# Block-causal attention in front of two feed-forward layers: scores of two heads in the row halves of the array, and a new order of steps

### Which function is being tuned?

```python
B, H, S, D = q.shape                      # 4, 8, 576, 64
scores = 1.0 / np.sqrt(D) * np.matmul(q, k.transpose(0, 1, 3, 2))
mask = (pos[:, None] // 64) >= (pos[None, :] // 64)
scores = np.where(mask, scores, -1000000000.0)
scores = scores - np.max(scores, axis=-1, keepdims=True)
attn = np.exp(scores)
attn = attn / (np.sum(attn, axis=-1, keepdims=True) + 1e-09)
attn_out = np.matmul(attn, v)
x = attn_out.transpose(0, 2, 1, 3).reshape(B * S, H * D)
x = moe(x)        # top 1 of 8 experts, d 512, f 1024, some tokens skipped
out = feed_forward(x)                     # 512 -> 2048 -> 512
```

### What does the change do?

The high and the low parts of a pair lie in two tensors, `qk_hi` and `qk_lo`, with head h in its own 64 partitions, and the DMAs that swapped halves are gone. The scores of both heads are issued in turn, each on 64 rows of the array and into a bank of its own, in three passes (high by high, high by low, low by high). The nine units become four steps: query tiles 0 and 1 of both heads, tile 2 of both, tile 3 of both, and the joint tile. The joint tile uses query tensors `both_hi` and `both_lo` that are zero where the heads cross. The transposes have two ring banks instead of three, and the score banks are two pairs. GpSimd splits both heads in one instruction. The value products stand in the first step of the next pair, the row products in its third.

```diff
...
-        RING = [bank[7], bank[3], bank[4]]
+        RING = [bank[0], bank[7]]
...
+        TILES_OF = [[0, 1], [2], [3], [FULL]]
+        EXPS_OF = [2 * len(t) for t in TILES_OF[:JOINT]] + [1]
...
             def load_step(n, par, more=True):
-                swap_high(n + 1, 1 - par, 0)
                 if more:
                     sp.wait_ge(qk_tr, QC * n + QC)
-                    load_half(n + 3, 0, 1 - par)
-                swap_low(n + 1, 1 - par, 0)
-                if more:
-                    load_half(n + 3, 1, 1 - par)
+                    load_qk(n + 3, 1 - par)
                 sp.wait_ge(pv_done, 2 * n)
...
             def split_pair(n, par, second=False):
                 pool.wait_ge(qk_evac, QC * n)
                 if not second:
...
+                    pool.wait_ge(s_done, STEPS_IN * (n - 1))
+                src = raw_t[:, par]
+                pool.tensor_tensor(qk_hi[:, par], src, zero_c[:].to_broadcast([P, 2 * S]), ALU.add).then_inc(hi_done, 1)
+                pool.wait_ge(hi_done, n)
+                pool.tensor_tensor(qk_lo[:, par], src, qk_hi[:, par].bitcast(F32), ALU.subtract).then_inc(lo_done, 1)
+                pool.wait_ge(lo_done, n)
+                both_tails(n, par)
+            pool.wait_ge(first_lo, 2)
+            both_tails(0, 0)
...
+            def scores(s, n, par, first=False):
+                if isinstance(n, int) and n == 0:
+                    pe.wait_ge(first_lo, 2)
                 else:
...
+                    pe.wait_ge(lo_done, n)
+                if first:
+                    if s == 1:
+                        pe.wait_ge(qk_evac, QC)
+                else:
+                    pe.wait_ge(p_done, exps_before(n, s - 1) if s >= 2 else exps_before(n - 1, s + 3))
+                if s == JOINT:
+                    pe.wait_ge(both_done, 4 * n + 4)
+                    for z in range(2):
+                        keys = slice(S + S // 2 * z, S + S // 2 * z + S // 2)
+                        for q, k in ((both_hi, qk_hi), (both_hi, qk_lo), (both_lo, qk_hi)):
+                            last = pe.matmul(score_bank(s, z)[:, 0:S // 2], q[:, par, :], k[:, par, keys],
+                                             start=k is qk_hi and q is both_hi, stop=q is both_lo)
+                else:
+                    for i in TILES_OF[s]:
+                        for q, k in ((qk_hi, qk_hi), (qk_hi, qk_lo), (qk_lo, qk_hi)):
+                            for h in range(2):
+                                pe.matmul(score_bank(s, h)[:, score_at(i):score_at(i) + keys_of(i)],
+                                          q[own(h), par, P * i:P * i + P], k[own(h), par, S:S + keys_of(i)],
+                                          start=i == TILES_OF[s][0] and q is k, stop=False, skip_group_check=True)
+                    for h in range(2):
+                        if s == 0:
+                            to = score_bank(s, h).rearrange("p (t c) -> p t c", c=2 * P)[:, :, HALF:P]
+                            ones = mask_r[own(h), :].rearrange("p (t c) -> p t c", t=2)
+                        else:
+                            to = score_bank(s, h)[:, keys_of(i) - HALF:keys_of(i)]
+                            ones = mask_r[own(h), 0:HALF]
+                        last = pe.matmul(to, mask_l[own(h), :], ones, start=False, stop=True, skip_group_check=True)
                 last.then_inc(s_done, 1)
...
+            def probs_t(s, h, n):
+                pe.wait_ge(p_done, exps_before(n, s + 1) if s == JOINT else exps_before(n, s, h + 1))
+                t = RING[(h + (s == 2)) % 2]
+                src = probs(s, h)
+                if s == JOINT:
+                    t, tiles = ring_banks, range(QT)
+                else:
+                    tiles = [score_at(i) // P + j for i in TILES_OF[s] for j in range(i + 1)]
+                for j in tiles:
+                    last = pe.transpose(t[:, P * j:P * j + P], src[:, P * j:P * j + P], ident[:])
                 last.then_inc(pt_tr, 1)
...
+            def probs_v(n, par, units):
+                if 0 in units:
+                    pe.wait_ge(v_loaded, 48 * n + 48)
+                    pe.wait_ge(pt_evac, TURNS * n + TURNS - 1)
+                    pe.wait_ge(head_part_done, n + 1)
+                for unit in units:
                     for h in range(2):
                         last = pe.matmul(O_MAIN[HALF * h:HALF * h + HALF, P * unit:MAIN], v_nat[:, unit, h, :],
-                                         p_t[:, h, unit, P * unit:MAIN], start=unit == 0, stop=unit == FULL - 1)
-                last.then_inc(pv_done, 1)
-                pe.wait_ge(pt_evac, UNITS * n + UNITS)
+                                         p_t[:, par, h, unit, P * unit:MAIN], start=unit == 0, stop=unit == FULL - 1)
+                if FULL - 1 in units:
+                    last.then_inc(pv_done, 1)
+            def probs_v_tail(n):
+                pe.wait_ge(pt_evac, TURNS * n + TURNS)
                 for j in range(QT):
                     for h in range(2):
                         last = pe.matmul(O_TAIL[HALF * h:HALF * h + HALF, 0:TAIL], v_nat[:, j, h, :],
                 last.then_inc(x_tr, 1)
             def pair(n, par, first=False, last=False):
...
+                pe.wait_ge(first_lo, 2) if first else pe.wait_ge(pt_evac, TURNS * n)
+                probs_t(0, 0, n)
+                if turns(n):
+                    qk_chunk(0, n + 2, par, RING[1][:, 3 * P:])
+                probs_t(0, 1, n)
+                scores(2, n, par)
+                if not first:
+                    probs_v(n - 1, 1 - par, range(FULL))
+                    probs_v_tail(n - 1)
+                pe.wait_ge(pt_evac, TURNS * n + 2)
+                probs_t(1, 0, n)
+                if turns(n):
+                    pe.wait_ge(qk_evac, QC * n + QC + 1)
+                probs_t(1, 1, n)
+                scores(JOINT, n, par)
+                pe.wait_ge(pt_evac, TURNS * n + 3)
+                if turns(n):
+                    qk_chunk(1, n + 2, par, RING[0])
+                pe.wait_ge(pt_evac, TURNS * n + 4)
+                probs_t(2, 0, n)
+                if turns(n):
+                    pe.wait_ge(qk_evac, QC * n + QC + 2)
+                probs_t(2, 1, n)
+                if not last:
+                    scores(0, n + 1, 1 - par)
+                if not first:
+                    to_rows(n - 1)
+                if turns(n):
+                    pe.wait_ge(pt_evac, TURNS * n + 5)
+                    qk_chunk(2, n + 2, par, RING[1])
+                pe.wait_ge(pt_evac, TURNS * n + 6)
+                if turns(n):
+                    pe.wait_ge(qk_evac, QC * n + QC + 3)
+                probs_t(JOINT, 0, n)
+                if not last:
+                    scores(1, n + 1, 1 - par)
...
+                    act.copy(k_to[:, 0:MAIN], t[:, 0:MAIN]).then_inc(qk_evac, 1)
+            def exps(s, n, par, first):
+                act.wait_ge(max_done, MAXIMA * n + s + 1)
+                for h in range(1 if s == JOINT else 2):
+                    if s >= 2:
+                        act.wait_ge(pt_tr, turns_before(n, s - 2, h + 1))
+                    elif not first:
+                        act.wait_ge(pt_tr, turns_before(n, 0) if s == 1 else turns_before(n - 1, 2, h + 1))
+                    for i in TILES_OF[s]:
+                        at, keys = score_at(i), keys_of(i)
+                        to = probs(s, h)[:, at:at + keys]
+                        if s == JOINT:
+                            to, src = to.rearrange("p (z c) -> p z c", z=2), joint_scores()
+                        else:
+                            src = score_bank(s, h)[:, at:at + keys]
+                        act.activation(to, src, ACT.Exp, bias=neg_max[:, i, h:h + 1],
+                                       accum_out=row_sum[:, par, i, h, 0:1]).then_inc(p_done, 1)
...
             def pair(n, par, first=False, last=False):
...
+                exps(1, n, par, first)
+                if turns(n):
+                    act.wait_ge(pt_evac, TURNS * n + 2)
+                    qk_out(0, n + 2, par, RING[1][:, 3 * P:])
+                if not first:
+                    o_out(n - 1)
+                exps(2, n, par, first)
+                if turns(n):
+                    qk_out(1, n + 2, par, RING[0])
+                exps(JOINT, n, par, first)
+                if turns(n):
+                    qk_out(2, n + 2, par, RING[1])
+                if not last:
+                    exps(0, n + 1, 1 - par, False)
...
+            def maxima(s, n):
+                dve.wait_ge(s_done, STEPS_IN * n + s + 1)
+                heads = score_banks[s % 2][:].rearrange("p (h c) -> p h c", h=2)
+                for i in TILES_OF[s]:
+                    if s == JOINT:
+                        last = dve.reduce_max(neg_max[:, i, 0:1], joint_scores(), AX.XY, negate=True)
+                    else:
+                        at = score_at(i)
```

(157 more changed lines are left out.)

144 lines of the change are left out of this document (43 added, 101 removed).

### What did one profiled run look like?

One profiled execution on the slowest core, in us unless ns is written; L12 is line 12 of the kernel. 1 busy time (PEld: TensorE's weight loads), 2 busy tenths in 40 slices (PEclk: granted clock), 3 DMA queues, 4 the chain that ended last, 5 costly groups with the idle time before them and its releaser, 6 DMA issues.

```text
span 843.4 us, 15166 instructions
## 1 busy us (share of the span) xinstructions
PE 800.3 (95%) x5137; PEld 700.7 (83%) x5138; DVE 445.8 (53%) x934; ACT 257.4 (31%) x621; POOL 259.1 (31%) x191
## 2 busy tenths in 40 slices
PE   6899999999579999999589999999999999999997
PEld 4677787786479899998579899989989999999996
DVE  4578778778856243244565643434443434444332
ACT  5465665565423322133211121121111112112111
POOL 7778778773012151104278910010000001000000
PEclk9899999999879999999979999999999999999999
DMA  7788888874829757068433220010002002001001
GB/s 159 189 203 235 235 213 227 231 206 123 287 78 326 251 158 247 31 215 303 158 91 100 63 75 0 0 42 33 0 0 75 0 0 75 0 0 38 1 1 38
DMA packets 94474, 99.16 MB, mean 118 GB/s; under 512 B 63984, under 2 KB 65136, under 8 KB 93936
## 3 DMA queue, kind: packets, MB, share of 16 engines
q1 hardware_dynamic: 85792, 70.89, 29.5%
q0 software_dynamic: 4208, 14.95, 6.2%
q10 hardware_dynamic: 4448, 13.01, 4.3%
HBM read 64.78 MB, written 20.19 MB: 101 GB/s over the span
## 4 chain that ended last, share of the span: by engine, by line
PE 91%; DVE 4%; DMA 1%; issue 1%; SPq 1%; ACT 0%; POOL 0%; DVEq 0%; POOLq 0%
PE bank L999 24%; PE bank L1010 23%; PE bank L947 11%; PE bank L961 9%; PE bank L817 5%; PE bank L805 5%; PE bank L828 4%; PE bank L852 2%; PE bank L798 2%; PE bank L771 2%; PE bank L834 1%; PE bank L985 1%; PE bank L934 1%; PE bank L807 1%; DMA u_sb<-y_slots,from_i 1%
## 5 line engine op out<-in xcount | busy, mean ns | idle before, releaser
L1534 DVE TENSOR_SCALAR g_sb<-bank,alpha_sb 128x384 f32<-128x384 f32 x96 | 59.3, 618 | 211.6 <-PE bank L999 211.5
L1191 ACT CAST g_hi<-g_sb 128x384 fp32r<-128x384 f32 x96 | 49.4, 515 | 321.0 <-DVE g_sb L1536 321.0
L999 PE MATMUL bank<-u_hi,wi_hi 128*128 128x384 f32 x384 | 130.2, 339 | 1.4 <-DVE u_lo L1507 1.4
L999 PE MATMUL bank<-u_hi,wi_lo 128*128 128x384 f32 x384 | 130.2, 339 | 0.0
L999 PE MATMUL bank<-u_lo,wi_hi 128*128 128x384 f32 x384 | 129.7, 338 | 0.0
L1010 PE MATMUL bank<-wo_lo,g_hi 128*128 128x512 f32 x285 | 112.7, 395 | 0.0
L1010 PE MATMUL bank<-wo_hi,g_lo 128*128 128x512 f32 x285 | 112.4, 394 | 0.0
L1010 PE MATMUL bank<-wo_hi,g_hi 128*128 128x512 f32 x285 | 111.7, 392 | 0.6 <-DVE g_lo L1540 0.6
L1079 ACT ACTIVATE p_sb<-bank,neg_max 128x128 f32<-128x128 f32 (+2 forms) x144 | 79.4, 552 | 66.9 <-DVE neg_max L1231 63.5
L947 PEld LDWEIGHTS bank<-rows_t,w_sb 128*128 128x128 f32 x832 | 97.4, 196 | 2.5 <-DVE rows_t L1449 1.5
L947 PE MATMUL bank<-rows_t,w_sb 128*128 128x128 f32 x832 | 97.6, 280 | 1.1 <-DVE rows_t L1449 1.1
(11 more groups left out here) (176 smaller groups left out, 1208.0 us busy)
## 6 DMA issues: line engine op xcount, KB each, us to landing
w_sb<-in_moe_w_dram ACTq DMA_DIRECT2D x6, 2048.0 KB, 8.0
w_sb<-in_moe_w_dram SPq DMA_DIRECT2D x6, 2048.0 KB, 10.0
qk_t<-qk_t SPq DMA_DIRECT2D x30, 288.0 KB, 3.4
w_sb<-in_moe_w_dram SPq DMA_DIRECT2D x16, 512.0 KB, 4.6
qk_t<-qk_t SPq DMA_DIRECT2D x34, 144.0 KB, 2.5
v_nat<-in_v_dram SPq DMA_DIRECT2D x32, 128.0 KB, 2.5
y_out<-in_moe_w_out_dram POOLq DMA_DIRECT2D x16, 256.0 KB, 2.9
out_dram<-y_out SPq DMA_DIRECT2D x16, 256.0 KB, 2.6
```

What stands on the lines that cost most here:

```text
L999: last = pe.matmul(dst, w[:, j, P * f:P * f + P], u[:, j, :], start=z == 0, stop=z == len(terms) - 1)
L1534: dve.tensor_scalar(g, a, 0.0, alpha_sb[:, f:f + 1], ALU.min, ALU.mult).then_inc(neg_done, 1)
```

### What were the times without the change?

| | |
|---|---|
| time, median of 3 runs | 845.14 us (843.28 to 846.15) |
| profiled execution: span | 843.4 us |
| TensorE matmul busy | 800.3 us (95%) |
| VectorE busy | 445.8 us (53%) |
| ScalarE busy | 257.4 us (31%) |
| GpSimd busy | 259.1 us (31%) |
| TensorE's share of the chain that ended last | 91% |
| DMA | 99.16 MB, 94,474 packets |

### What did the forecast say?

The prediction took TensorE to bound the attention, without a gap at 12.55 us a pair. From 845.1 us it took 9 us over fifteen pairs and 3 us at the start, giving 833 us; the strongest opposite case gave 854 us.

### What happened to the run time?

| | before | after |
|---|---|---|
| time, median | 845.06 us (843.28 to 846.15, 4 runs) | 856.75 us (856.13 to 859.49, 4 runs) |
| profiled execution: span | 843.4 us | 855.3 us |
| TensorE matmul busy | 800.3 us | 793.1 us (93%) |
| VectorE busy | 445.8 us | 438.4 us |
| GpSimd busy | 259.1 us | 206.5 us |

A forecast was written before the change was run, and what follows sets the result against it.

The forecast's parts named there:

- the two terms that make up the pair: Attention, per pair: TensorE's own work of about 11.35 us plus waits of 0.6 us, giving 11.95 us.
- TensorE is the bound in the attention before the change: Attention stage: the chain of waits is TensorE without a gap, 12.55 us a pair, sixteen times in a row.
- Scores of two heads at once: Attention score matmuls: 3,840 column steps instead of 5,120, about 2.07 us a pair instead of 2.76 us, 0.69 less.
- Joint scores 0.89 us, masks 0.2 us less: Attention, per pair: joint unit from 1.18 to 0.89 us; masks, eight to three concurrent pairs, 0.2 us less.
- Transposes and row products keep their work: Attention on TensorE: transposes, value products and row products were to keep their work, with no time saved or added.
- Waits of 0.6 us a pair: Attention: TensorE waits for the joint copy and ScalarE's q and k evacuations, 0.6 us a pair after hiding.
- Fifteen pairs at 0.6 us less each, 9 us: Attention: a pair falls to 11.95 us, 0.6 us less, which over fifteen pairs saves 9 us.
- The start gains 3 us: Start of the attention: the swaps of halves vanish, one of them 3.48 us on the chain; counted as 3 us.
- Behind the attention nothing changes: Stages after the attention: no change in time was forecast.
- The way to the other side: Attention: every hand-over exposed, 1.98 us a pair against 1.2 us saved; pair 0.8 us longer, time 854 us; no chance given.

### Why was the prediction wrong?

The forecast was 833 us, faster; the time was 856.75 us against 845.06 us, slower by 11.7 us (ratio 1.0144).

**The main cause** is that TensorE, which had run the attention without a gap, now stands still 1.30 us a pair at three hand-overs, against 0.25 us of matmul work saved: 12.55 us became 13.60 us. The transposes share two PSUM banks instead of three, and the new order puts TensorE straight behind ScalarE's evacuation of the k chunk (0.75 us idle), that of the q chunk (0.33 us) and VectorE's joint copy (0.23 us). Each of the three waits also costs about 0.2 us of TensorE's own time when it starts again. It was shown twice. With the three copies cut to 64 columns a pair took 12.55 us. With all copies whole, but the k chunk's transposes ahead of the row products and the joint copy ahead of VectorE's work on them, a pair took 12.58 us and the kernel 842.83 us, 0.9977 (0.9959 to 0.9995) of the time before. This mended kernel keeps the two banks, so the order of the steps can do without the third; no run gives the third bank back to the changed order.

**The steps that failed** are the two terms that make up the pair. TensorE's own work was put at 11.35 us and was 12.30 us (0.95 us missed), and the waits, of which other work was to hide the most, were put at 0.6 us and were 1.30 us (0.70 us missed); together the pair came out 1.65 us above the forecast of 11.95 us. Of the 0.95 us in TensorE's work about 0.45 us are the scores, 0.4 us the transposes and 0.2 us the row products, less 0.1 us for the joint scores.

Point by point:

- *TensorE is the bound in the attention before the change.* Right: over four pairs of the kernel before it waited for nothing.
- *Scores of two heads at once take 2.07 us instead of 2.76 us a pair, by columns.* Wrong size: they took 2.5 us (0.89 us for tiles 0 and 1, 0.72 us for tile 2, 0.91 us for tile 3). The heads do run at once, two matmuls of 512 keys starting 0.24 us behind the two before, where one whole-array matmul of 512 keys takes 0.23 us. But passes of 128 and of 256 keys both start 0.11 to 0.17 us apart, about the pace at which their weight loads start (0.11 us), and the half-array scores begin 0.17 us late behind whole-array transposes. With these scores put back on the whole array, a pair took 13.61 us instead of 13.60 us in the changed order, and 12.59 us instead of 12.58 us in the mended one: the change on the scores, for which the rest was made, was worth nothing on TensorE. (The whole-array kernels were executed once each, and they add both heads up; their pairs are the measure, not their time.)
- *Joint scores 0.89 us, masks 0.2 us less.* Right: the joint scores took 0.80 us instead of 1.18 us, the masks 0.16 us instead of 0.36 us.
- *Transposes and row products keep their work.* This step failed. The 25 transposes of probabilities took 3.5 us a pair instead of 3.08 us; the three restarts behind a wait, about 0.2 us each, are more than that difference (five transposes 0.78 us behind a wait, 0.56 us without). The row products took 1.44 us instead of 1.24 us straight behind the half-array masks (1.30 us behind whole-array masks).
- *Waits of 0.6 us a pair, after what other work hides.* This step failed too. The places were named rightly and the size was half of the truth: 1.30 us. I took it that other work hides most of an evacuation; behind the k chunk nothing stands, as the joint transposes need both banks, and TensorE waited out the whole copy, 0.75 us for 0.58 us of ScalarE's work.
- *Fifteen pairs at 0.6 us less each, 9 us.* Fourteen took 12.5 us more, and the final pair 2.9 us less.
- *The start gains 3 us.* It gained 2.1 us, and 1.4 us in another execution of the same start.
- *Behind the attention nothing changes.* Wrong: 2.5 us were lost because SyncE issues its last stores only behind the fifteenth pair's value products, which came 10.4 us late. With seven of them issued earlier the stretch from the last value products to the first expert matmul went from 25.7 back to 23.4 us. The time of the kernel can't confirm it: 855.04 us against 856.75 us, with a spread of 4.8 us. Another 1.9 us came in the dense layer, about 0.7 us of it from TensorE's clock.
- *The way to the other side* named the right mechanism, every hand-over exposed, and gave 854 us. That its number is so near is partly luck: it has 1.98 us of waits against 1.2 us saved, and the runs showed 1.30 us against 0.25 us. It should have been weighed more: three hand-overs sit ahead of transposes that need the very bank, and the order of the instructions tells it.

The section "PSUM Bottleneck" of the Trainium skill's page "TensorEngine Tiling (Array Packing)" says that tiling speeds up TensorE but not the evacuation of PSUM, which may become the limit after a speedup of four. The traces agree in the first half: the evacuations took 0.59 and 0.80 us before and 0.60 and 0.83 us after. But it is not the tiling that made TensorE wait for them here: with the scores on the whole array the same 1.30 us a pair remained, and it was the order of the steps that took 0.75 us of them away.

### What carries over to other kernels?

When an engine is busy without a gap, a new order has to be walked through bank by bank before its saving is counted: for each write into a bank, which copy releases it, how long that copy is, and what stands between. A wait, even one of 0.23 us, also costs a restart of about 0.2 us, and a queue that is released late can carry the delay past the stage (2.5 us here). Matmuls on half the array saved little here where they were short: those of 128 and of 256 keys started 0.11 to 0.17 us apart alike, and the change from whole to half array took 0.17 us of the 0.21 us that the scores of tiles 0 and 1 save.

### What did the runs show of the hardware?

**The array's change of shape.** In the changed kernel the first weight load of tile 0's half-array scores is held back behind whole-array transposes (start, length, what, idle before):

```profile
60.18 0.19 PEld L750 LDWEIGHTS bank<-qk_hi 64*128 64x128 f32 x2 [0.17 <-issue]
```

In the mended kernel with its scores on the whole array, the load at the same place has no idle time before it. It starts with the last transpose, at 59.52 us, and that transpose runs to 59.79 us:

```profile
59.52 0.19 PEld L750 LDWEIGHTS bank<-qk_hi 128*128 128x128 f32 x1
```

The Trainium skill's page "TensorE: Matmul & The Clock Gate" says under "What overlaps and what doesn't" that a weight load overlaps a running matmul only where its row group differs. The 0.17 us could be read that way, as the half-array load wants rows that the transposes still use. The whole-array load wants them as well and does overlap, 0.27 us of matmul with 0.19 us of load, so for whole-array work the rule does not hold here. The measurement decides. What these rows show is a cost of 0.17 us for the change from whole to half array; why the load is held back there, no run here shows.

**The clock at the start of the dense layer.** Both kernels enter it at half clock, 1.2 GHz, after TensorE had been idle for 9.1 us before and 9.4 us after the change. Before, it was back at 2.4 GHz 3.7 us after the first matmul of the layer (427.88 us), after the change 5.3 us after it (438.03 us); the granted clock is the sixth column after the window and its length, first before, then after:

```profile
428.00:432.00 4.00, 4.00 (x13) 4.00 (x14) 2.80 (x1) 0.00 (x0) 3.86 (x2) 0.52 0.12 46
432.00:436.00 4.00, 4.00 (x25) 3.93 (x24) 2.82 (x5) 1.03 (x2) 3.37 (x4) 1.00 0.30 66
```

```profile
440.00:444.00 4.00, 4.00 (x15) 4.00 (x15) 2.07 (x3) 0.48 (x1) 3.64 (x3) 0.56 0.10 25
444.00:448.00 4.00, 3.25 (x19) 2.96 (x18) 2.81 (x4) 0.55 (x2) 3.57 (x4) 1.00 0.29 107
```

The 1.6 us longer at half clock cost about 0.7 us: the 36th matmul of 384 columns starts 8.0 us after the first one before, 8.7 us after it in the changed kernel. Then comes a gap ahead of the first output matmul, which costs 0.9 us. VectorE's `g_lo` is in front of it and took 1.53 us; the one in front of the first output matmul before took 0.55 us (start, length, what, idle before):

```profile
446.15 1.53 DVE L1554 TENSOR_TENSOR g_lo<-g_sb,g_hi 128x384 fp32r<-128x384 f32 x1
...
447.83 0.47 PE L999 MATMUL bank<-wo_hi,g_hi 128*128 128x512 f32 x1 [0.75 <-DVE g_lo L1554]
```

From the first matmul of the layer to the first output matmul it is 8.2 us before and 9.8 us after. In the kernel with the three copies cut to 64 columns the clock came back as late (5.2 us after the first matmul) but there was no such gap, and it is 8.7 us. So the clock alone is not the whole difference. The code there is the same in both kernels; why VectorE's instruction took longer is open, and neither part was tried by a run of its own.
